# Identity products on TensorE before and between the first head's row maxima

## The edit

Before the first maximum of head 0, PE waits until `rows_t` of the first pair is written and the identity is rounded, then issues 28 products of the rounded 128x128 identity with itself. Before each of the other eleven maxima of head 0 it issues two such products. All write the first 128 columns of bank 1, whose next user (`scores`) starts afresh. No other engine's instructions are changed.

```diff
+            def keep_running(n):
+
+                if n > 2:
+                    pe.wait_ge(cl_dve, 4)
+                    pe.wait_ge(const_dve, N_CONST_DVE)
+                for i in range(n):
+                    t.matmul(psum[:, 1, 0:P], ident_r[:], ident_r[:], start=True, stop=True)
+
             def maxima(h, w):
                 G, i, p = h // 2, h % 2, h // 2 % 2
+                if h == 0 and w == 0:
+                    keep_running(28)
                 if w == 0:
 
                     pe.wait_ge(placed1[p], (G // 2 + 1) * N_P1)
                     pe.wait_ge(rounded, N_RND * G + 5 + i)
                     wait(pe, m_copied, h)
+                if h == 0 and w > 0:
+                    keep_running(2)
                 wait(pe, max_taken, U * h + w + 1 - NM)
                 j, f = divmod(w, 2)
                 t.matmul(ps_max[w % NM], q1[p][0:KM, i, P * j:P * j + P],
```

## The computation

```python
# q, k, v: (2, 8, 768, 64)   centroids: (8, 16, 64)
q_assign = argmax(einsum(q_n, c_n))              # cluster of each query
k_assign = argmax(einsum(k_n, c_n))              # cluster of each key
mask = q_assign[:, :, :, None] == k_assign[:, :, None, :]
scores = where(mask, q @ k.T / sqrt(64), -1e9)
scores = scores - scores.max(-1)                 # the row maxima
attn = exp(scores); attn = attn / (attn.sum(-1) + 1e-9)
x = attn @ v                                     # -> (1536, 512)
x = moe(x)    # RMS norm, silu(x w_gate) * (x w_val), w_out; d_ff 1536
x = moe2(x)   # x w_in, s * relu(.)**2 + b, w_out;           d_ff 2048
```

## Baseline

| what | value |
|---|---|
| time of the profiled execution | 840.13 us |
| its span | 838.3 us |
| TensorE (PE) busy | 799.4 us, 95% |
| VectorE (DVE) busy | 515.8 us, 62% |
| ScalarE (ACT) busy | 337.3 us, 40% |
| GpSimd (POOL) busy | 225.5 us, 27% |
| PE's share of the chain that ended last | 65% |
| PE busy in the windows 10–15, 15–20, 20–25, 25–30 us | 0.03, 0.94, 4.11, 2.88 us |
| PE busy in the windows 30–35, 35–40, 40–45 us | 4.73, 5.00, 4.87 us |
| granted TensorE clock in each of these windows | 1.00 |

### One profiled run, no edit

The page is one execution under the profiler, slowest core; times in us unless marked ns, Lnnn a source line. Parts: engine busy times, 40 slices in busy tenths (PEclk is TensorE's granted clock), DMA queues, the critical chain, the costliest instruction groups (busy, mean ns, idle before and its releaser), DMA issues.

```text
span 838.3 us, 11733 instructions
## 1 busy us (share of the span) xinstructions
PE 799.4 (95%) x3777; PEld 606.6 (72%) x3777; DVE 515.8 (62%) x868; ACT 337.3 (40%) x583; POOL 225.5 (27%) x167
## 2 busy tenths in 40 slices
PE   2899999999997999999989999999999999999997
PEld 1555656556654888878868888878888888878886
DVE  2656766766663845566877555466776546466664
ACT  4356755775753322243423323233434322233322
POOL 5377877788757500000420000000200000000000
PEclk9999999999998999999999999999999999999999
DMA  5234333523332333123232522213232532213221
GB/s 163 85 87 114 71 108 105 130 70 80 73 101 85 89 109 98 65 76 101 75 100 75 201 99 88 88 51 109 92 100 87 190 113 75 88 61 114 97 82 61
DMA packets 38006, 80.82 MB, mean 96 GB/s; under 512 B 6232, under 2 KB 10328, under 8 KB 37968
## 3 DMA queue, kind: packets, MB, share of 16 engines
q1 hardware_dynamic: 37776, 80.26, 31.0%
q10 hardware_dynamic: 192, 0.10, 0.1%
HBM read 62.98 MB, written 3.15 MB: 79 GB/s over the span
## 4 chain that ended last, share of the span: by engine, by line
PE 65%; DVE 2%; issue 0%; POOL 0%; ACT 0%; DVEq 0%; ACTq 0%
PE psum L992 8%; PE psum L986 8%; PE psum L987 8%; PE psum L1019 5%; PE psum L1004 5%; PE psum L1020 5%; PE psum L1005 5%; PE psum L1024 5%; PE psum L1010 5%; PE psum L965 4%; PE psum L966 4%; PE psum L970 4%; DVE h_all L776 0%; DVE acc L774 0%; DVE k L695 0%
## 5 line engine op out<-in xcount | busy, mean ns | idle before, releaser
L633 DVE TENSOR_REDUCE m_half<-psum 128x1 f32<-128x384 f32 x192 | 102.2, 555 | 68.3 <-PE psum L843 65.7
L445 ACT ACTIVATE p_all<-psum 128x384 f32<-128x384 f32 x192 | 86.5, 488 | 81.4 <-PE psum L831 80.9
L986 PE MATMUL psum<-x_hi,q 128*128 128x512 f32 x288 | 113.2, 393 | 0.0
L987 PE MATMUL psum<-x_hi,k 128*128 128x512 f32 x288 | 113.0, 392 | 0.0
L352 POOL TENSOR_TENSOR acc<-acc,p_all 128x768 f32<-128x768 f32 x56 | 102.8, 1836 | 13.8 <-ACT p_all L445 11.2
L750 DVE TENSOR_TENSOR acc<-p_all,psum 128x512 f32<-128x512 f32 x36 | 24.7, 687 | 122.8 <-ACT p_all L559 122.8
L507 ACT ACTIVATE q<-raw 128x512 fp32r<-128x512 f32 x84 | 53.1, 632 | 113.6 <-PE psum L1024 73.0
L362 POOL TENSOR_TENSOR x_lo<-xn,x_hi 128x512 fp32r<-128x512 f32 x12 | 17.6, 1487 | 296.7 <-ACT x_hi L496 296.7
L559 ACT ACTIVATE p_all<-psum 128x512 f32<-128x512 f32 x36 | 21.6, 599 | 172.4 <-PE psum L992 172.4
L843 PE MATMUL psum<-k,q 80*128 80x384 f32 x192 | 72.9, 412 | 18.0 <-DMA k<-rows_t 9.0
L992 PE MATMUL psum<-x_lo,q 128*128 128x512 f32 x288 | 78.1, 392 | 5.0 <-POOL x_lo L362 5.0
(11 more groups left out here) (124 smaller groups left out, 1524.0 us busy)
## 6 DMA issues: line engine op xcount, KB each, us to landing
raw<-w_dram SPq DMA_DIRECT2D x132, 256.0 KB, 3.0
raw<-w_dram SPq DMA_DIRECT2D x36, 512.0 KB, 3.6
raw<-qk_dram SPq DMA_DIRECT2D x8, 768.0 KB, 4.6
vv<-v_dram SPq DMA_DIRECT2D x8, 384.0 KB, 3.3
k<-k SPq DMA_DIRECT2D x8, 384.0 KB, 3.5
q<-lo SPq DMA_DIRECT2D x8, 384.0 KB
x_t<-x_h SPq DMA_DIRECT2D x32, 96.0 KB, 2.3
out_dram<-p_all SPq DMA_DIRECT2D x12, 256.0 KB, 2.4
```

The source lines that it names most:

```text
L445: s.activation(p_of(h, kt)[:, HALF * e:HALF * e + HALF], psum[:, n % NS, 0:HALF], ACT.Exp, scale=SCALE).then_inc(exped, 1)
L633: d.tensor_reduce(m_half[:, w // 2, w % 2:w % 2 + 1], ps_max[w % NM], AX.X, ALU.max).then_inc(max_taken, 1)
L986: t.matmul(bank, wi_hi[par][:, q], x_hi[:, c, :], start=(c == 0), stop=False)
L987: t.matmul(bank, wi_lo[par][:, q], x_hi[:, c, :], start=False, stop=False)
```

## Forecast, written ahead of the run

PE was taken to bound head 0's stretch: 3.0 us saved there, plus about 0.7 in the first maxima, less some 0.3 of late start, made 3.4 us, hence 836.7 us, range 834.0 to 840.2.

## Measured

Run time stayed within half a per cent, up by 0.31%.

The kernel with the identity products takes 843.16 us, the median of 22 runs from 839.61 to 844.76; in the same comparison the kernel before takes 840.2 us. The ratio is 1.0031, with a 95% interval of 1.0018 to 1.0045: slower, by 2.6 us at the ratio. The times of each kernel fall into two groups (before 836.84 to 837.96 and 839.48 to 841.64 us, after 839.61 to 840.76 and 842.76 to 844.76 us); group against group the medians differ by 2.76 and 2.66 us, and the profile before is of the upper group, that of after of the lower.

A forecast was written before the change was run, and what follows sets the result against it.

The forecast's parts named there:

- If PE then reaches its quick pace before 29.64: Head 0 from 29.64 to 39.81 us: fillers bring PE's quick pace beforehand, shrinking its 10.17 us of work to 6.0.
- What one product takes: Ahead of head 0's first maximum: 0.11 us each by columns, perhaps more by weight load; start moves 0 to 1.5 us.
- The cost of the pairs: Between head 0's maxima: two products use time PE waits for VectorE, 0.33 us a pair, so no cost was counted.
- And keeps it: After head 0's maxima: PE holds the quick pace; the risk was a fall in 2 us of turning and copying maxima.
- What the quick pace is worth: Head 0's scores: VectorE's 7.2 us bounds instead of PE's 10.17 us, saving 3.0 us, nearly all arriving at the end.
- The way to the other side: Start of head 0: products over 0.25 us, first maximum 3 us late, pace falls again: 843 us; slower had 0.07.

## Review

### Why the prediction was wrong

The forecast was 836.7 us, in a range of 834.0 to 840.2; the kernel took 843.16 us (840.2 before).

**The main cause.** The products put off the first head's scores by 2.76 us (32.40 us instead of 29.64) and bought back little: 2.2 us of delay were still there when head 5's maxima were turned (101.75 us instead of 99.52). The 28 took 6.03 us, 0.215 us each, where 4.3 us were free between the writing of the first pair's rows and their landing, so the first maximum started at 20.82 us instead of 19.06; the pairs between the maxima cost another 1.00 us; and PE stayed at its slow pace, 384 columns every 0.32 us, until about 41 us, where it had been about 40 us before. With 18 products ahead and none between, the first maximum started at 19.05 us and the kernel took 840.07 us, the time of before: the loss is this delay and nothing else.

**"If PE then reaches its quick pace before 29.64."** This is the step that failed. The forecast set no condition on the kind of matmul that would bring the quick pace (384 columns every 0.18 us) before head 0's scores start at 29.64 us, and gave no row for it. PE's records show it busy from 14.79 to 29.67 us with 50 products and 12 maxima, and the pace stayed at 0.32 us for 384 columns, the lower level of 1.2 GHz, until the scores of head 0 had run to about 41 us. With q values in place of the identity nothing changed (842.88 us). With products of 384 columns in the same places, 10 ahead and one between the maxima, the quick pace came at 23.8 us, and the kernel took 838.57 us. So the form of the products decided, and their data did not; which side of the form (the few columns, or a weight load with each) stays open.

**What one product takes.** The forecast gave 0.11 us by its columns and "by its weight load perhaps more", let the start slip by 0 to 1.5 us, and put some 0.3 us of it into the sum; at 0.215 us the slip was 1.76 us. The cost of the pairs was left out, since they were to run in PE's wait for VectorE, read as 0.33 us for two maxima. That is the wait at the first two only; at the others it is 0.18 to 0.19 us in the profile before, and four products take four times 0.215 us. The Trainium skill, "TensorE: Matmul & The Clock Gate", section "LDWEIGHTS (loading the stationary operand)", says that a load takes its columns divided by 1.2 GHz, whatever the number of rows. An estimate by that page is 0.107 us for the load, and with 0.107 us for 128 columns at the lower level 0.213 us if neither hides behind the other; the trace agrees with this sum, with 0.215 us from start to start, but does not show its two parts, as its records of the loads (0.33 us each) overlap. At 384 columns consecutive starts were 0.32 us apart, the columns' own time at 1.2 GHz, so there the load hid.

**"And keeps it."** The forecast saw the 2 us of turning and copying the maxima as a risk, and rightly. With products of 384 columns but the waits there left empty (0.85 us for VectorE and 1.09 us for ScalarE), the granted clock fell to 0.5 by 31 us and the first P·V call, the eight matmuls by v, took 2.38 us. With five such products in each wait the pace held, the call took 1.51 us, and the kernel took 833.67 us.

**What the quick pace is worth.** The sum was right in kind: 3.0 us in head 0's scores, reckoned from VectorE's 7.2 us for twelve maxima and a transpose in place of PE's 10.17 us. Once the pace held, that stretch took 6.54 us, because only nine of the twelve maxima lie in it: 3.6 us. And it was kept, as forecast: the 4.1 us gained when head 1's maxima were turned (38.15 us instead of 42.24) were still there at head 5's.

**The way to the other side.** The strongest rival in the forecast (products of over 0.25 us each, a first maximum 3 us late, and a pace that falls again) gave 843 us. That this is close to the measured time is partly luck: the late start was real but 1.76 us, the pairs' 1.00 us, which it had at nothing, made up for the rest, and the pace did not fall again, since it had never risen.

### What to carry to other kernels

Here the pace rose after filler matmuls of 384 columns, as wide as the kernel's own, and not after filler of 128 columns. So give filler the form of the work after which the pace is seen to rise in the same kernel, let it end when the awaited data lands, and fill every later wait up to the real work too; with all three the start gained 4.1 us, with none of them it lost 2.8 us. Judge the pace by the distance between starts of equal matmuls, before and after, and not by PE's busy time. Measure what one filler matmul takes, start to start, before choosing their number: what does not fit into the wait is paid in full on the path. And compare two profiles at several points, since a later change of the clock can hide a delay or add to a gain (1.3 us here).

### What the runs showed of the hardware

- PE's busy time did not foretell its pace. It read 5.00 of 5.00 us in the windows 15–20 and 20–25 us of the changed kernel while the pace stayed at the lower level. The Trainium skill, "TensorE: Matmul & The Clock Gate", section "What's actually happening", says that the slow state is the default and that recent busyness of PE releases it. The slow start of the trace agrees; but 15 us that the profile counts as busy, with products of 128 columns, brought no release, and there the measurement decides.
- The granted clock read 1.00 in all windows up to 40 us of the kernels before and after, while 384 columns took 0.32 us there and 0.18 us later. With products of 384 columns it read 0.53 in the window from 31 to 38 us, at the same 0.32 us. So at the start, before the first change that it shows, this column is not to be trusted here.
- Two shorter waits cost the pace near 28 us: with products of 384 columns and q values in both operands, the granted clock fell between 27 and 29 us (0.67, then 0.50), where PE had waited 0.85 us, worked for 0.63 us and waited 1.09 us.
- A wait of 2.7 us for VectorE, near 425 us, was followed by a fall of the granted clock (0.84 over 420 to 431 us) in the profile before, and by none (1.00) in the profile after. The eight matmuls behind it took 3.28 us in the one and 1.94 us in the other. The same wait does not always cost the pace; what decides was not tried.
